# Two VectorE tasks of layer 1 given to ScalarE, and one weight conversion moved in the order

### Which function is being tuned?

```python
# attention, per chunk c and head
scores = scale * (q_c @ k_full.T);  scores -= max(scores)
a = exp(scores);  a = a / (sum(a) + 1e-9)
x[c] = a @ v_full
# layer 1
r = maximum(x @ w_in, 0.0)
x = (s * (r * r) + b) @ w_out
# layer 2
h = x @ w_in2
out = (h - tanh(h)) @ w_out2
```

### Which lines change?

ScalarE makes the turned copy of tiles 1 to 5 (the first tile's, before the duets, stay with VectorE), and the second f tile's square in layer 1, as two activations: Square, then Copy with the scale s. The first f tile's square stays with VectorE. The up weights of pair 2 are converted from item 17 instead of 21, which also moves their low parts to items 19 and 20 and the load of pair 3 to item 22.

```diff
@@ -171,6 +171,7 @@
         c22_added = sem("c22_added")
         c11_act = sem("c11_act")
         act_done = [sem("act_done0"), sem("act_done1")]
+        squared = sem("squared")
         value_ready = [sem("value_ready0"), sem("value_ready1")]
         g_hi_ready = [sem("g_hi_ready0"), sem("g_hi_ready1")]
         g_ready = [sem("g_ready0"), sem("g_ready1")]
@@ -198,7 +199,7 @@
             return ITEMS * (N_PASS * (w // DUETS) - DUETS)
 
         def in_at(w):
-            return (0, 5, 21, 31)[w] if w < DUETS else turn_of(w) + (20, 38, 66, 86)[w % DUETS]
+            return (0, 5, 17, 31)[w] if w < DUETS else turn_of(w) + (20, 38, 66, 86)[w % DUETS]
 
         def out_at(w):
             return (5, 20, 39, 50)[w] if w < DUETS else turn_of(w) + (36, 58, 83, 98)[w % DUETS]
@@ -586,6 +587,12 @@
                                                accum_out=den[:, v, hd, c:c + 1])
                 ins.then_inc(probs_exp, 1)
 
+            def quad_turned_copy(A, v):
+                act.wait_ge(probsT_ready, QUADS * A + v + 1)
+                act.wait_ge(context_ready, QUADS * A + v - SLOTS + 1)
+                nc.scalar.activation(probsT[:, v % SLOTS].rearrange("p (b u) q -> p b u q", b=2), turned_at(A, v),
+                                     ACT.Copy).then_inc(probsT_copied, 1)
+
             def quad_copy(A, v):
                 act.wait_ge(context_ready, QUADS * A + v + 1)
                 if v == 0 and A > 0:
@@ -626,6 +633,13 @@
                     nc.scalar.activation(th[:, n % 2, 1], t, ACT.Tanh).then_inc(act_done[1], 1)
                 else:
                     nc.scalar.activation(t, t, ACT.Relu).then_inc(act_done[1], 1)
+
+            def square_c2(n):
+                t = t_sb[:, n % 2, 1]
+                act.wait_ge(act_done[1], n + 1)
+                nc.scalar.activation(t, t, ACT.Square).then_inc(squared, 1)
+                act.wait_ge(squared, n + 1)
+                nc.scalar.activation(t, t, ACT.Copy, scale=s_ap).then_inc(value_ready[1], 1)
 
             def act_c12(n):
                 act.wait_ge(c12_added, n + 1)
@@ -685,6 +699,8 @@
                         act_c11(n)
                     if i == 10:
                         act_c2(n)
+                        if not second(n):
+                            square_c2(n)
                     if i == 12:
                         g_his(n, 1)
                         act_c12(n)
@@ -692,6 +708,8 @@
                         for c in range(4):
                             for v in due(S_AT, A, at, 2 + c):
                                 quad_exp(A, v, c)
+                        for v in due(T_AT, A, at, 1):
+                            quad_turned_copy(A, v)
                         for v in due(C_AT, A, at, 1):
                             quad_copy(A, v)
                     if g > 0 and at in DRAIN_AT and DRAIN_AT[at] % 2 == 0 and (g - 1) // TILES % 2 == 0:
@@ -880,7 +898,7 @@
                         add_c22(n)
                     if i == 9:
                         add_c21(n)
-                    if i == 10:
+                    if i == 10 and second(n):
                         value(n, 1)
                     if i == 11:
                         add_c12(n)
@@ -893,8 +911,6 @@
                             quad_peak(A, v)
                         for v in due(N_AT, A, at):
                             quad_norm(A, v)
-                        for v in due(T_AT, A, at, 1):
-                            quad_turned_copy(A, v)
                     if g > 0 and at in DRAIN_AT and (DRAIN_AT[at] % 2 == 1 or (g - 1) // TILES % 2 == 1):
                         drain(g - 1, DRAIN_AT[at])
                     if ITEMS * n + i in in_lo_at:
```

### Where does the old version spend its time?

One profiled execution on the slowest core, in us unless ns is written; L12 is line 12 of the kernel. 1 busy time (PEld: TensorE's weight loads), 2 busy tenths in 40 slices (PEclk: granted clock), 3 DMA queues, 4 the chain that ended last, 5 costly groups with the idle time before them and its releaser, 6 DMA issues. The chain is left out here.

```text
span 1117.7 us, 23775 instructions
## 1 busy us (share of the span) xinstructions
PE 1093.1 (98%) x9504; PEld 970.7 (87%) x9504; DVE 767.8 (69%) x1440; ACT 501.0 (45%) x1225; POOL 113.1 (10%) x132
## 2 busy tenths in 40 slices
PE   6899999999999999999999999999999999999998
PEld 5678888888899999999898898999988889989987
DVE  5767676766678767667688766666677676666664
ACT  6655455555556434334345434334345434334331
POOL 2340000000024300000024300000013300000000
PEclk9999999999999999999999999999999999999999
DMA  7645344444123321221133221011022331231221
GB/s 277 207 154 189 110 157 129 145 138 144 65 95 114 132 114 39 76 114 38 76 133 113 95 76 39 38 76 39 38 95 91 118 114 38 76 114 38 77 76 38
DMA packets 28670, 112.74 MB, mean 101 GB/s; under 512 B 3088, under 2 KB 3216, under 8 KB 21648
## 3 DMA queue, kind: packets, MB, share of 16 engines
q1 hardware_dynamic: 28272, 111.16, 27.4%
q10 hardware_dynamic: 288, 0.07, 0.0%
HBM read 79.76 MB, written 31.46 MB: 100 GB/s over the span
## 5 line engine op out<-in xcount | busy, mean ns | idle before, releaser
L469 PE MATMUL h_ps<-x_hi,up_hi 128*128 128x256 f32 x1344 | 386.2, 287 | 6.8 <-DVE t_sb L777 1.7
L471 PE MATMUL h_ps<-x_hi,up_lo 128*128 128x256 f32 x1344 | 380.9, 283 | 0.0
L470 PE MATMUL h_ps<-x_lo,up_hi 128*128 128x256 f32 x1344 | 380.6, 283 | 0.0
L469 PEld LDWEIGHTS h_ps<-x_hi,up_hi 128*128 128x128 f32 x1344 | 256.0, 190 | 36.5 <-issue 6.0
L470 PEld LDWEIGHTS h_ps<-x_lo,up_hi 128*128 128x128 f32 x1344 | 256.5, 191 | 16.8
L471 PEld LDWEIGHTS h_ps<-x_hi,up_lo 128*128 128x128 f32 x1344 | 256.3, 191 | 0.0
L488 PE MATMUL acc_ps<-g_hi,down_hi 128*128 128x512 f32 x384 | 153.3, 399 | 0.5 <-DVE g_lo L822 0.5
L489 PE MATMUL acc_ps<-g_lo,down_hi 128*128 128x512 f32 x384 | 151.6, 395 | 0.0
L493 PE MATMUL acc_ps<-down_lo,g_hi 128*128 128x512 f32 x384 | 151.5, 395 | 0.0
L492 PE MATMUL acc_ps<-down_hi,g_hi 128*128 128x512 f32 x384 | 151.3, 394 | 0.0
L490 PE MATMUL acc_ps<-g_hi,down_lo 128*128 128x512 f32 x384 | 149.7, 390 | 0.0
(11 more groups left out here) (97 smaller groups left out, 1571.7 us busy)
## 6 DMA issues: line engine op xcount, KB each, us to landing
qkv_sb<-qkv_in SPq DMA_DIRECT2D x80, 320.0 KB, 4.2
x_raw<-x_scratch SPq DMA_DIRECT2D x18, 1024.0 KB, 4.8
part_scratch<-y SPq DMA_DIRECT2D x12, 1024.0 KB, 3.8
y<-part_scratch SPq DMA_DIRECT2D x12, 1024.0 KB, 4.7
in_raw<-w_up_in SPq DMA_DIRECT2D x16, 512.0 KB, 3.5
out_raw<-w_down_in SPq DMA_DIRECT2D x16, 512.0 KB, 4.4
x_scratch<-x_raw SPq DMA_DIRECT2D x6, 1024.0 KB, 8.4
x_scratch<-y SPq DMA_DIRECT2D x6, 1024.0 KB, 3.8
```

Of the source, the lines that this page charges most:

```text
L469: pe.matmul(h, wh, xh, start=(k == 0 and prod in OPENS), stop=False, skip_group_check=True)
L470: pe.matmul(h, wh, xl, start=False, stop=False, skip_group_check=True)
L471: mm = pe.matmul(h, wl, xh, start=False, stop=(k == 1), skip_group_check=True)
```

### How fast was the old version?

| what | before |
|---|---|
| time, median of 3 runs | 1118.34 us (1116.05 to 1119.01) |
| the profiled execution's own time / its span | 1119.47 us / 1117.7 us |
| TensorE matmul busy, share of the span | 1093.1 us, 98% |
| VectorE busy | 767.8 us, 69% |
| ScalarE busy | 501.0 us, 45% |
| GpSimd busy | 113.1 us, 10% |
| TensorE busy from 430 to 560 us (pass 1) | 130.00 of 130.00 us |
| VectorE L809, the square, 128x512, 96 times | 74.7 us, 778 ns each |
| ScalarE L644, high part, 128x512, 96 times | 69.5 us, 724 ns each |

### What was predicted before the run?

TensorE was taken to bound the kernel; 2 to 2.5 us won back against 2.3 us lost gave net near zero, so 1117.6 us, range 1114.5 to 1121.5 (faster 0.17, within 0.3% 0.69, slower 0.14).

### Did it help?

Slower: a run takes 0.72% more time than it did.

The changed kernel took 1125.59 us (median of 4 runs, 1125.15 to 1125.72) beside 1117.33 us for the kernel before (4 runs, 1116.05 to 1119.01). The ratio is 1.0072, with a 95% interval of 1.0058 to 1.0087: slower by 0.7%. The profiled execution took 1125.68 us and spans 1123.9 us.

A forecast was written before the change was run, and what follows sets the result against it.

The forecast's parts named there:

- the sum of losses, 2.3 us: First pass: turned copies some 0.45 us later for four tiles, 1.8 us, plus about 0.5 us for the sooner weight conversion.
- one weight conversion: On ScalarE, the sooner weight conversion stands ahead of one more turned copy: about 0.5 us lost.
- the second pass was put down as out of reach: Second pass, which also gets the square on ScalarE: TensorE shows no gap, so freeing VectorE there buys nothing.
- ScalarE "has room": ScalarE, busy 73.31 of 130 us in the worst stretch, can take two 0.63 us passes and a 0.6 us copy.
- The prediction's strongest way to the slower side: First pass, 24 duets: in-order ScalarE falls behind, TensorE waits about 0.35 us each, 8 us: 1126 us; slower overall 0.14.
- the loss by turned copies behind the square: First quad of four later tiles: turned copy follows relu, square and scale on ScalarE, some 0.45 us later, 1.8 us together.
- 2 to 2.5 us were to be won back from VectorE's queue: TensorE's waits caused by VectorE's queue: about 1.1 us from normalised probabilities and about 1 us from other VectorE waits.
- The wait of 1.09 us for normalised probabilities: Where the third pair's low parts stand in VectorE's queue: moving them four items sooner, square gone, should clear about 1.1 us.

### Why was the prediction wrong?

It forecast 1117.6 us, no change, with 1121.5 us as the upper end; the kernel took 1125.59 us, beside 1117.33 us before.

The main cause of the slowdown is that the square of the second f tile, one 0.75 us instruction on VectorE before, became two activations that stand one behind the other in ScalarE's list, ahead of the high part and of the turned copy. With the turned copies alone on ScalarE, the square back on VectorE and the weight conversion back at item 21, the kernel took 1114.87 us; with the square on ScalarE too, and nothing else, 1126.58 us. With the second of the two activations (0.72 us) left out it took 1116.2 us. With about as much ScalarE work put back behind the high part it took 1118.18 us, at nearly the same ScalarE busy time as the whole change (569.3 and 571.4 us). The high part is what VectorE needs for its low part: its wait for it in layer 1 went from 19.2 to 50.0 us with the whole change, and was 29.8 us without the second activation and 29.9 us with the work behind the high part.

The step that failed first: the sum of losses, 2.3 us, held only later turned copies and one weight conversion. For the later high part it put nothing, and the second pass was put down as out of reach, since TensorE was busy 130.00 of 130 us there before. That shows that nothing can be gained, but it says nothing of what may be lost. The trace after loses 4.6 us on the trace before between 298 and 616 us, by the starts of the same TensorE instructions. Only about half of it shows as idle time: from 430 to 560 us TensorE reads busy for 129.99 of 130 us after the change, and still falls back by 0.77 us. The loss is seen best where a weight conversion falls into the chain. Before, on ScalarE (start, us, instruction):

```profile
365.60 0.63 ACT L628 ACTIVATE t_sb<-t_sb 128x512 f32<-128x512 f32 x1 [2.72 <-DVE t_sb L792]
366.14 1.04 ACT L568 ACTIVATE up_hi<-in_raw 128x1024 fp32r<-128x1024 f32 x1
367.09 0.71 ACT L644 ACTIVATE g_hi<-t_sb,sb_sb 128x512 fp32r<-128x512 f32 x1
```

After, ScalarE and then VectorE and TensorE in the same duet:

```profile
368.07 0.63 ACT L635 ACTIVATE t_sb<-t_sb 128x512 f32<-128x512 f32 x1 [3.11 <-DVE t_sb L810]
368.73 0.63 ACT L640 ACTIVATE t_sb<-t_sb 128x512 f32<-128x512 f32 x1
369.40 0.72 ACT L642 ACTIVATE t_sb<-t_sb,sb_sb 128x512 f32<-128x512 f32 x1
370.03 1.04 ACT L569 ACTIVATE up_hi<-in_raw 128x1024 fp32r<-128x1024 f32 x1
370.97 0.71 ACT L658 ACTIVATE g_hi<-t_sb,sb_sb 128x512 fp32r<-128x512 f32 x1
...
371.71 0.75 DVE L840 SCALAR_TENSOR_TENSOR g_lo<-t_sb,sb_sb,g_hi 128x512 fp32r<-128x512 f32 x1 [1.68 <-ACT g_hi L658]
...
375.05 0.41 DVE L791 TENSOR_TENSOR u<-h_ps,s 128x256 f32<-128x256 f32 x1
...
375.52 0.39 PE L470 MATMUL h_ps<-x_hi,up_hi 128*128 128x256 f32 x1 [1.02 <-DVE u L791]
```

Before, the conversion of 1.04 us ran on ScalarE while VectorE squared, and the high part began 1.49 us after the start of relu. After, square, scale and conversion all stand in one list, and it began 2.90 us after it. VectorE stood 1.68 us in front of the low part, did the low parts of the weights and the next square behind it, and came so late to the addition of u that TensorE stood still for 1.02 us. At the seam to layer 2 TensorE waited 1.34 us where it had waited 0.42 us:

```profile
612.00 0.36 PE L470 MATMUL h_ps<-x_hi,up_hi 128*128 128x256 f32 x1 [1.34 <-DVE t_sb L795]
```

There the work's place in the list is not what counts: with about as much ScalarE work behind the high part TensorE still waited 1.35 us at the seam, and without the second activation 0.69 us.

The second step that failed: that ScalarE "has room", from 73 of 130 us busy. Its room was not where the work was put. The two engines had worked at the same time on two chains, and the change made one list of them. The prediction's strongest way to the slower side, 1126 us through late ScalarE work, was right in that late ScalarE work made the kernel slower. But it saw snapshots, exponentials and x copies late by 0.35 us in each duet of the first pass, and not the high part. In the traces the loss against the kernel with only the turned copies on ScalarE is 3.0 us up to 47 us, and then falls mainly on the tiles' context products, the seams and the tiles' first duets, in both passes. That its 1126 us lies near the measured time is therefore luck.

Third, the loss by turned copies behind the square was right in kind and size: 0.45 us each for four tiles was said; the weight load's wait went from 0.56 to 1.08 us at one of them, and TensorE waits 0.60 to 0.65 us at all four. For tiles 1 to 5 together its waits for turned copies went from 1.8 to 3.9 us, where the prediction had 2.3 us of loss. But the prediction set it against the kernel before, where the copy stood behind VectorE's square. Alone on ScalarE the copies gained at their places, 2.4 us from 47 to 298 us. In part therefore copies and square, with -3.9 us (only the copies moved) and +6.3 us (only the square moved), make 8 to 9 us together and not 2.4.

Fourth, 2 to 2.5 us were to be won back from VectorE's queue, and in sum nothing of it showed: TensorE's waits for turned copies and for normalised probabilities grew. The wait of 1.09 us for normalised probabilities, which the earlier weight conversion was to clear, became 1.36 us: VectorE now waited there for ScalarE's exponentials (a wait of 1.70 us), two of which stood behind square and scale. With the conversion put back to item 21 that wait was 2.45 us, 0.49 us of which is only that TensorE came there sooner; so the trace has about 0.6 us for the move, where about 1.1 us had been forecast. The times, 1126.58 us with item 21 and 1125.59 us with item 17, do not resolve it, since their intervals overlap.

What was argued and not tried: that a square in one activation with the factor kept, or the turned copy put ahead of the square in ScalarE's list, would keep the gain.

### What carries over to other kernels?

Before work is moved to an engine with a lower busy share, follow the chain that it belongs to: an instruction that ran beside the other engine's work becomes one more in a single list, and what stands behind it may come late by its whole length, plus whatever it had hidden (here the high part began 2.90 us after the start of relu, before 1.49 us). A bound engine without gaps can gain nothing there, but it can lose; look for how much later its next input may come, and compare the starts of its instructions, since a busy share may hide the loss. Two moves to the same engine are to be timed alone and together, since here one of them gained 0.3% alone, the other lost 0.6%, and both together lost 0.7 to 0.9%.

### What did the hardware show that had not been expected?

ScalarE's two halves of the square differ: 0.63 us for the Square, 0.72 us for the Copy whose scale is read from a tile, both 128x512. The Trainium skill ("ScalarE: Activation LUTs", section "What ACT_TABLE_LOAD costs") gives 186 ns + 0.833 ns per column and some 93 ns for each pointer operand, an estimate of 0.61 and 0.71 us; this trace agrees (0.63 and 0.72 us).

TensorE's clock in the first 50 us differs from execution to execution, also of the same kernel, as the single runs below show. Stretches of the kernel after (start:end, length, then TensorE, its weight loads, VectorE, ScalarE and GpSimd busy with their instructions, the granted clock, DMA share, GB/s):

```profile
25.00:30.00 5.00, 2.72 (x18) 2.14 (x18) 5.00 (x7) 2.97 (x6) 2.55 (x3) 0.99 1.00 306
30.00:35.00 5.00, 4.49 (x78) 4.12 (x79) 3.77 (x8) 2.51 (x4) 2.42 (x3) 0.50 0.91 336
```

After a stretch in which TensorE was busy for 2.72 of 5 us, the granted clock fell to 0.50, the 1.2 GHz level. Matmuls of 256 columns start 0.12 us apart at 26.7 us and 0.21 us apart at 31 us in this trace; in the kernel before they start 0.21 us apart until 38.2 us and 0.12 us apart from 39.3 us on, although the profile's table gives a granted clock of 1.00 for it from the start. TensorE was thus 3.2 us ahead of the kernel before at 29.8 us, and level with it at 47.2 us: a wait of 1.52 us for low parts of the inputs and one of 2.91 us for the late low part of f took most of it, and after the second of them the clock fell to 0.50 again (44 to 47 us).

With only the turned copies on ScalarE the same early clock left 2.9 us at 47.2 us, so part of that kernel's gain over the kernel before may be the clock and not the copies; the 2.4 us that it gained from there to 298 us are the copies'. The single runs, sorted by their mean granted clock, bear this out. Of the kernel before, nine of the 16 beside this experiment read 1.000 and took 1118.72 to 1119.78 us, seven read 0.994 to 0.998 and took 1115.74 to 1117.64 us. With only the copies moved two read 1.000 and took 1115.72 and 1115.73 us, five read 0.995 to 0.998 and took 1114.36 to 1116.06 us. At like readings the copies thus gain 2.4 to 3.2 us by the medians. The four runs of the whole change all read 0.995; against the seven of the kernel before that read below 1.000 they are 8.6 us slower, so the loss is not the clock's.
